# Giving the second item of the expert stage its own buffers and its own place in the order

## The edit

Item 1 (`NEXT`) gets a turned buffer `xT_next`, the turn bank `psT[:, 1]` and the output bank `psO[:, 1]`. On TensorE the halves of items 0 and 1 are interleaved, and `down(1)` leaves the loop; the rows of item 3 are turned inside it, ahead of its chunk 5. On ScalarE the copy `high_hT(1)` and on VectorE `low_hT(1)` move ahead of what waits for the sorted array and for `meta`. The three loops start at item 2 in place of item 1. The output of item 0 no longer has to leave its bank before `down(1)` starts.

```diff
--- before.py
+++ after.py
@@ -40,6 +40,7 @@
     DC = DM // P
     FC = F // P
     FFC = FF // P
+    ROWS_AT = 5
     GT = 3
     NG = TILES // GT
     GW = GT * P
@@ -215,7 +216,9 @@
         raw_late = x_sb[:, :, :].rearrange("p t d -> p (t d)")[:, 0:CHUNKS * CHUNK].rearrange("p (b n) -> p b n", b=CHUNKS)
-        xT, _, h_sb, hT = at_once([("xT", [P, 2, DM], F32R), ("x2T_rest", [P, 2 * DC * GW - 2 * DM], F32), ("h_sb", [P, F], F32), ("hT", [P, 2, F], F32R)])
+        xT, xT_next, _, h_sb, hT = at_once([("xT", [P, 2, DM], F32R), ("xT_next", [P, 2, DM], F32R),
+                                            ("x2T_rest", [P, 2 * DC * GW - 4 * DM], F32), ("h_sb", [P, F], F32),
+                                            ("hT", [P, 2, F], F32R)])
         x2T_even = sb("x2T_even", [P, 2, DC, GW], F32R)
         th = sb("th", [P, 2, GW])
         sb("h_sb_rest", [P, F - 2 * GW])
@@ -423,6 +426,16 @@
 
         def hid(b):
             return ps[:, b % 4, 0:GW]
+
+        NEXT = 1
+
+        def xT_of(t):
+
+            return (psT[:, 1, :], xT_next) if t is NEXT else (psT[:, 0, :], xT)
+
+        def y_bank(t):
+
+            return psO[:, 1, :] if t is NEXT else psO[:, 0, :]
 
         FIRST_TURNS = (4, 5, 7)
         TURNS = 4
@@ -1092,46 +1105,56 @@
                 else:
                     pe.wait_ge(first_landed[t], 16)
                 rows = xs_in if picked is None else picked
+                place, _ = xT_of(t)
                 for c in range(DC):
-                    mm = pe.transpose(psT[:, 0, c * P:(c + 1) * P], rows[:, c * P:(c + 1) * P], ident[:, :])
+                    mm = pe.transpose(place[:, c * P:(c + 1) * P], rows[:, c * P:(c + 1) * P], ident[:, :])
                 mm.then_inc(xs_trans, 1)
 
-            def up(t, first=False):
+            def expert_of(t):
                 e = pe.value_load(item_e_i[0:1, bass.ds(t, 1)], min_val=0, max_val=E - 1)
-                lo = pe.snap((e % 2) * (2 * SLOT))
+                return e, pe.snap((e % 2) * (2 * SLOT))
+
+            def up_half(t, n, lo, first=False):
+                _, rows_in = xT_of(t)
+                for px, pw in PASSES:
+                    if first and px == 1:
+                        pe.wait_ge(xT_ready, t + 1)
+                    for c in range(DC):
+                        mm = pe.matmul(psS[:, 0, n, :], rows_in[:, px, c * P:(c + 1) * P],
+                                       ring[:, bass.ds(lo + (pw * SLOT + c * F + n * 512), 512)],
+                                       start=(c == 0 and px + pw == 0), stop=(c == DC - 1 and px == 1))
+                mm.then_inc(h_psum, 1)
+
+            def up(t):
+                e, lo = expert_of(t)
                 pe.wait_ge(w_ready, e * CHUNKS + CHUNKS // 2)
-                if first:
-                    pe.wait_ge(xT_high, t + 1)
-                else:
-                    pe.wait_ge(xT_ready, t + 1)
+                pe.wait_ge(xT_ready, t + 1)
                 for n in range(F // 512):
-                    for px, pw in PASSES:
-                        if first and px == 1:
-                            pe.wait_ge(xT_ready, t + 1)
-                        for c in range(DC):
-                            mm = pe.matmul(psS[:, 0, n, :], xT[:, px, c * P:(c + 1) * P],
-                                           ring[:, bass.ds(lo + (pw * SLOT + c * F + n * 512), 512)],
-                                           start=(c == 0 and px + pw == 0), stop=(c == DC - 1 and px == 1))
-                    mm.then_inc(h_psum, 1)
+                    up_half(t, n, lo)
+
+            def hidden_half(t, n):
+                pe.wait_ge(h_ready, 2 * t + n + 1)
+                for c in range(4):
+                    f = n * 512 + c * P
+                    mm = pe.transpose(psS[:, 1, n, c * P:(c + 1) * P], h_sb[:, f:f + P], ident[:, :])
+                mm.then_inc(hT_psum, 1)
 
             def turn_hidden(t):
                 for n in range(F // 512):
-                    pe.wait_ge(h_ready, 2 * t + n + 1)
-                    for c in range(4):
-                        f = n * 512 + c * P
-                        mm = pe.transpose(psS[:, 1, n, c * P:(c + 1) * P], h_sb[:, f:f + P], ident[:, :])
-                    mm.then_inc(hT_psum, 1)
-
-            def down(t, first=False):
-                e = pe.value_load(item_e_i[0:1, bass.ds(t, 1)], min_val=0, max_val=E - 1)
-                lo = pe.snap((e % 2) * (2 * SLOT))
+                    hidden_half(t, n)
+
+            def down(t, first=False, between=None):
+                e, lo = expert_of(t)
                 pe.wait_ge(w_ready, (e + 1) * CHUNKS)
                 if not first:
                     pe.wait_ge(y_ready, t)
                 pe.wait_ge(hT_ready, 2 * t + 2)
+                place = y_bank(t)
                 for c in range(FC):
+                    if between is not None and c == ROWS_AT:
+                        turn_rows(between)
                     for px, pw in PASSES:
-                        mm = pe.matmul(psO[:, 0, :], hT[:, px, c * P:(c + 1) * P],
+                        mm = pe.matmul(place, hT[:, px, c * P:(c + 1) * P],
                                        ring[:, bass.ds(lo + (pw * SLOT + DC * F + c * DM), DM)],
                                        start=(c == 0 and px + pw == 0), stop=(c == FC - 1 and px == 1))
                 mm.then_inc(items_done, 1)
@@ -1185,13 +1208,25 @@
             pe.wait_ge(row0_ready, 1)
             turn_rows(0, first_rows[0])
             keep_warm(WARM_PICKED).then_inc(rows_warm, 1)
-            up(0, first=True)
-            turn_rows(1, first_rows[1])
-            turn_hidden(0)
-            up(1)
+            e, lo = expert_of(0)
+            pe.wait_ge(w_ready, e * CHUNKS + CHUNKS // 2)
+            pe.wait_ge(xT_high, 1)
+            up_half(0, 0, lo, first=True)
+            turn_rows(NEXT, first_rows[NEXT])
+            up_half(0, 1, lo)
+            e, lo = expert_of(NEXT)
+            hidden_half(0, 0)
+            pe.wait_ge(w_ready, e * CHUNKS + CHUNKS // 2)
+            pe.wait_ge(xT_ready, NEXT + 1)
+            up_half(NEXT, 0, lo)
+            hidden_half(0, 1)
+            up_half(NEXT, 1, lo)
             turn_rows(2, first_rows[2])
             down(0, first=True)
-            with pe.Fori(1, ITEMS - 2) as t:
+            turn_hidden(NEXT)
+            up(2)
+            down(NEXT, first=True, between=3)
+            with pe.Fori(2, ITEMS - 2) as t:
                 turn_hidden(t)
                 up(t + 1)
                 turn_rows(t + 2)
@@ -1471,7 +1506,8 @@
                 dve.wait_ge(xT_high, t + 1)
                 if not picked:
                     dve.tensor_copy(meta[:, bass.ds(t, 1), :].rearrange("p o x -> p (o x)"), xs_in[:, GATE:TOKEN + 1])
-                low_of(xT[:, 1, :], psT[:, 0, :], xT[:, 0, :]).then_inc(xT_ready, 1)
+                place, rows_in = xT_of(t)
+                low_of(rows_in[:, 1, :], place, rows_in[:, 0, :]).then_inc(xT_ready, 1)
 
             def low_hT(t):
                 for n in range(F // 512):
@@ -1486,7 +1522,7 @@
                     dve.wait_ge(y_stored, 16 * t)
                 dve.tensor_copy(y_sb[:, DM:YW], of_item(t, 1))
                 dve.wait_ge(items_done, t + 2)
-                dve.tensor_scalar(y_sb[:, 0:DM], psO[:, 0, :], of_item(t, 0), None, ALU.mult).then_inc(y_ready, 1)
+                dve.tensor_scalar(y_sb[:, 0:DM], y_bank(t), of_item(t, 0), None, ALU.mult).then_inc(y_ready, 1)
 
 
             def keep_tokens(g):
@@ -1544,8 +1580,11 @@
             low_xT(1, picked=True)
             low_hT(0)
             low_xT(2, picked=True)
+            low_hT(NEXT)
             copy_y(0, first=True)
-            with dve.Fori(1, ITEMS - 2) as t:
+            low_xT(3)
+            copy_y(NEXT)
+            with dve.Fori(2, ITEMS - 2) as t:
                 low_hT(t)
                 low_xT(t + 2)
                 copy_y(t)
@@ -1717,10 +1756,11 @@
 
             def high_xT(t):
                 act.wait_ge(xs_trans, t + 1)
-                act.activation(xT[:, 0, :], psT[:, 0, :], ACT.Copy).then_inc(xT_high, 1)
-
-            def relu(t):
-                for n in range(F // 512):
+                place, rows_in = xT_of(t)
+                act.activation(rows_in[:, 0, :], place, ACT.Copy).then_inc(xT_high, 1)
+
+            def relu(t, halves=(0, 1)):
+                for n in halves:
                     act.wait_ge(h_psum, 2 * t + n + 3)
                     act.activation(h_sb[:, n * 512:(n + 1) * 512], psS[:, 0, n, :], ACT.Relu).then_inc(h_ready, 1)
 
@@ -1793,15 +1833,21 @@
             act.wait_ge(map_ready, 2)
             act.wait_ge(row0_ready, 1)
             high_xT(0)
-            relu(0)
-            high_xT(1)
+            relu(0, (0,))
+            high_xT(NEXT)
+            relu(0, (1,))
             high_hT(0)
             relu(1)
             high_xT(2)
+            high_hT(NEXT)
             act.wait_ge(x_scattered, 16 * TILES)
             load_rows(3)
+            relu(2)
```

(5 more changed lines are left out.)

## What the kernel has to compute

```python
# q, k, v: (4, 8, 576, 64); 2304 tokens of 512 after attention
scores = scale * q @ k.T
scores = where(scores >= max(scores) - tau, scores, -1e9)
x = softmax(scores) @ v                       # heads joined: (2304, 512)

logits = x @ w_gate                           # 8 experts, top 1
for e in range(8):                            # w1[e] 512x1024, w2[e] 1024x512
    mask = expert_idx == e
    out[mask] = gate_w[mask, None] * (np.maximum(x[mask] @ w1[e], 0.0) @ w2[e])

h = out @ w_in                                # 512x2048
return (h - np.tanh(h)) @ w_out               # 2048x512
```

## Baseline

| what | us |
|---|---|
| median of 3 executions | 1075.83 |
| lowest and highest | 1074.0 and 1076.73 |
| the profiled execution's own time | 1075.08 |
| its span | 1072.7 |
| TensorE matmuls busy (PE) | 1031.7 (96%) |
| GpSimd busy (POOL) | 743.2 (69%) |
| VectorE busy (DVE) | 697.5 (65%) |
| ScalarE busy (ACT) | 471.6 (44%) |
| PE's share of the chain that ended last | 90% |

### One profiled run, no edit

How to read it: one execution, slowest core, us unless ns; L and a number is a source line. 1 busy time by engine, 2 the same in 40 slices (tenths; PEclk the granted TensorE clock), 3 DMA queues, 4 the chain that set the end, 5 groups by cost and what they waited for, 6 DMA issues and landing times.

```text
span 1072.7 us, 18515 instructions
## 1 busy us (share of the span) xinstructions
PE 1031.7 (96%) x5928; PEld 875.1 (82%) x5929; DVE 697.5 (65%) x1530; ACT 471.6 (44%) x945; POOL 743.2 (69%) x634
## 2 busy tenths in 40 slices
PE   7899999999995899999999999999999999999997
PEld 6677877777764688888888888999999999999995
DVE  7688898888975222322333227997777878777775
ACT  6687877778762122222222224434333333433332
POOL 5576675756623858967899604888778788787785
PEclk9999999999998999999999999999999999999999
DMA  5555655655523635443556511010000100000000
GB/s 113 128 126 137 185 137 146 173 143 144 144 94 133 243 126 210 166 166 147 196 205 225 177 58 50 1 31 11 23 27 30 30 11 21 30 29 2 11 20 29
DMA packets 98183, 109.42 MB, mean 102 GB/s; under 512 B 62592, under 2 KB 62592, under 8 KB 97600
## 3 DMA queue, kind: packets, MB, share of 16 engines
q1 hardware_dynamic: 86880, 85.40, 27.2%
q10 hardware_dynamic: 8112, 12.88, 3.6%
q0 software_dynamic: 3120, 10.24, 2.5%
HBM read 67.42 MB, written 27.32 MB: 88 GB/s over the span
## 4 chain that ended last, share of the span: by engine, by line
PE 90%; POOL 4%; DVE 2%; issue 1%; ACT 1%; DMA 1%; SPq 0%; POOLq 0%; DVEq 0%; ACTq 0%
PE ps L1153 19%; PE ps L1168 18%; PE ps L1134 12%; PE ps L1112 11%; PE ps L909 8%; PE ps L973 7%; PE ps L948 6%; PE ps L1002 2%; PE ps L1122 2%; POOL x_sorted L792 2%; PE ps L884 1%; PE ps L959 1%; PE ps L1096 1%; POOL ring L652 1%; PE ps L1144 1%
## 5 line engine op out<-in xcount | busy, mean ns | idle before, releaser
L831 POOL TENSOR_SCALAR x_sb<-h_sq 128x384 f32<-128x384 f32 x96 | 148.5, 1547 | 8.1
L1134 PE MATMUL ps<-ring,hT 128*128 x600 | 144.7, 397 | 3.7 <-POOL ring L652 3.6
L1112 PE MATMUL ps<-ring,xT 128*128 x600 | 142.7, 393 | 1.0 <-DVE xT L1465 0.8
L644 POOL TENSOR_TENSOR ring<-x_sb,ring 128x2048 fp32r<-128x2048 f32 x30 | 138.1, 4603 | 2.5
L1134 PEld LDWEIGHTS ps<-ring,hT 128*128 128x128 f32 x600 | 112.0, 190 | 26.8 <-issue 4.2
L1112 PEld LDWEIGHTS ps<-ring,xT 128*128 128x128 f32 x600 | 110.8, 188 | 23.2 <-issue 1.4
L828 POOL TENSOR_SCALAR poly<-h_sq 128x384 f32<-128x384 f32 x96 | 57.6, 600 | 101.0 <-ACT h_sq L1757 94.0
L1229 DVE TENSOR_REDUCE neg_max<-ps 128x1 f32<-128x576 f32 x144 | 107.1, 753 | 26.0 <-PE ps L909 25.0
L1243 DVE SCALAR_TENSOR_TENSOR probs<-ps,thresh,probs 128x576 f32<-128x576 f32 x144 | 115.7, 812 | 4.4 <-ACT probs L1600 1.1
L909 PE MATMUL ps<-k_hl,q_dup 128*128 128x288 f32 (+1 forms) x640 | 116.7, 313 | 1.8 <-DVE probs L1243 1.6
L830 POOL TENSOR_TENSOR poly<-poly,h_sq 128x384 f32<-128x384 f32 x96 | 104.3, 1086 | 8.0
(11 more groups left out here) (188 smaller groups left out, 1784.8 us busy)
## 6 DMA issues: line engine op xcount, KB each, us to landing
x_sb<-in_moe_w_dram SPq DMA_DIRECT2D x26, 1024.0 KB, 6.0
q_dup<-q_dup SPq DMA_DIRECT2D x30, 288.0 KB, 3.1
y_ranked<-y_sb ACTq DMA_DIRECT2D x25, 256.5 KB, 3.5
x_sorted<-y_sb SPq DMA_DIRECT2D x12, 514.0 KB, 4.2
xs<-x_sorted ACTq DMA_DIRECT2D x22, 257.0 KB, 2.7
k_hl<-k_low SPq DMA_DIRECT2D x30, 160.0 KB, 2.5
v_in<-in_v_dram SPq DMA_DIRECT2D x32, 128.0 KB, 2.5
raw_early<-in_moe_w_dram SPq DMA_DIRECT2D x16, 256.0 KB, 3.3
```

Source lines behind the costliest of these rows:

```text
L644: pool.tensor_tensor(ring[:, low:low + CHUNK], raw, ring[:, high:high + CHUNK].bitcast(F32), ALU.subtract).then_inc(w_ready, 1)
L831: pool.tensor_scalar(is_large[:, b, :], h_sq[:, b, :], T_SQ, None, ALU.is_ge).then_inc(large_ready, 1)
L1112: mm = pe.matmul(psS[:, 0, n, :], xT[:, px, c * P:(c + 1) * P], ring[:, bass.ds(lo + (pw * SLOT + c * F + n * 512), 512)], start=(c == 0 a ...
L1134: mm = pe.matmul(psO[:, 0, :], hT[:, px, c * P:(c + 1) * P], ring[:, bass.ds(lo + (pw * SLOT + DC * F + c * DM), DM)], start=(c == 0 and p ...
```

## Timing with the edit

New time over old: 0.996, so close to no change.

| kernel | median us | lowest to highest | executions |
|---|---|---|---|
| before | 1075.46 | 1074.0 to 1076.73 | 6 |
| changed | 1071.28 | 1069.64 to 1071.88 | 6 |

The ratio is 0.996, with a 95% interval of 0.9947 to 0.9973: faster by about 4.2 us. The profiled execution of the changed kernel took 1070.7 us and has a span of 1068.9 us.

What follows compares the result with a forecast made beforehand. TensorE was taken as the busy engine at the start of the expert stage, losing time in four places. 1075.8 - 6.6 of losses removed + 0.5 of new wait = 1069.7 us, in a range of 1067.6 to 1072.2.

Steps and rivals of the forecast that it cites:

- The sum of the gains: TensorE losses up to `up(3)`: 0.80 + 0.64 + 3.59 + 1.6 = 6.6 us, so `up(3)` starts near 372.9 instead of 379.50.
- the new waits: TensorE at `down(2)`, held by item 2's hidden copy, together with item 4's rows through busy DMA queues: 0.5 us given back.
- the wait before `down(1)`: 3.59 us on TensorE, put down to GpSimd's split; claimed to come from item 1's turned hidden layer, ended by VectorE at 371.25.
- `down(1)` was slow because the clock had fallen: 24 matmuls of `down(1)` take 7.31 us against 5.70 in `up(3)`; the clock fell after idle time, costing 1.6 us.
- item 2's hidden part held behind the first store of y until 379.1: ScalarE holds item 2's hidden copy behind that store until 379.1, where TensorE wants `down(2)` at 378.8.
- The prediction's way to the other side: Item 4's rows or first store about 2 us late, clock drop 1.6 us more: about 1073.2 us; within 0.3%: chance 0.10.
- the rest would move up whole: Later stages: TensorE waits only 0.6 us in all to the end, and its own progress releases GpSimd's later splits.

## Review

### Why the prediction was right in its direction and too high in its gain

Forecast were 1069.7 us, 6.1 us less than before; measured 1071.28, 4.2 us less than the 1075.46 of the kernel before, measured beside it. The time lies in the upper part of the stated range of 1067.6 to 1072.2. The sum of the gains came out 0.7 us too low and the new waits 2.4 us too low; the first error hid part of the second, and the width of the range took up the rest.

**The main cause of the gain is the order of the copies.** ScalarE and VectorE stood at their waits for the sorted array and for item 0's gates, with the hidden copies of item 1 behind them, although those copies needed neither. With only these copies, and on ScalarE item 2's rectification, moved ahead in the kernel before, and no new buffer or bank, the time was 1071.08 us against 1074.61, so 3.5 of the about 4.2 us; in the traces the stretch from the first sorted store to item 4's first matmul fell from 52.28 to 48.28 us, and to 47.89 and 48.29 in two traces of the whole change.

**That the wait before `down(1)` was put down to the wrong engine: right.** The profile of the kernel before names GpSimd's weight split for the 3.59 us, and the prediction took VectorE's late hidden part instead. GpSimd's split runs on unchanged, from 362.64 to 371.81 us, while `down(1)` of the changed kernel starts in the middle of it, at 365.97.

**That `down(1)` was slow because the clock had fallen: right, and about the right size.** The forecast gave 1.6 us to it. With 24 idle turns put into the wait, and item 1 taken out of TensorE's loop for it, its 24 matmuls took 5.75 us instead of 7.31, the granted clock from 372 to 380 us was 1.00 instead of 0.82 of 2.4 GHz, and the time fell from 1074.84 to 1073.45 us. That it was not the first pass through the loop is shown by the kernel with the order of the copies alone: there `down(1)` was in that pass and took 5.73 us.

**The sum of what goes, 6.6 us: slightly low.** From the first matmul of item 0 to the turning of item 2's hidden layer it was 37.96 us before (340.75 to 378.71) and 30.70 after (341.19 to 371.89), 7.3 us less. An idle time in the trace counts only from the modelled end of the matmul ahead. After 5.70 us of `up(3)` the next turn starts 5.55 us behind its start, and after a turn of 0.60 us the next matmuls start 0.35 us behind it, so each wait is worth 0.15 to 0.3 us more than its row says.

**The new waits, put at 0.5 us: this is the term that failed.** They cost 2.9 us: the next stretch, from turning item 2's hidden layer to turning item 3's, took 12.25 us before (378.71 to 390.96) and 15.14 after (371.89 to 387.03). It has three parts.

- 1.8 us before `up(3)`. `up` starts 0.79 us after the hidden turn where nothing holds it, so at 372.68; it started at 374.50. VectorE's copy of the gate and token, 128x2, began at 370.64 and ended at 373.72, when GpSimd's instruction did. The prediction had VectorE ready in time because it took the copy for the short one it is; in the kernel before this copy took 1.11 us at the same place, off the path, and between 0.17 and 2.72 us elsewhere, which was there to be read. With two one-column copies in its place (at most 155 ns each) this wait was gone, and the time was 1069.17 us, 1.3 us below the 1070.44 of the changed kernel in another set, or 1.8 to 2.2 us by the traces.
- 0.3 us for the rows of item 4. Their load is issued once item 3's low part is there. The copy put it at 374.39, and the rows landed 5.9 us later, at 380.3.
- 0.8 us before `down(2)`, named issue. TensorE had just stood still for the rows, and the load of the item's expert into a register, which stands behind that wait, then has nothing to hide behind. With this load moved ahead of the wait and nothing else changed, `down(2)` started 0.41 us after the rows instead of 1.16. The prediction did not have this term at all.

The one new wait that the prediction did work out, item 2's hidden part held behind the first store of y until 379.1, was right in its time: the low part was ready at 379.36. In the changed kernel it was covered by the three others, and it showed (0.77 us) only when the copy no longer held up the rest.

The prediction's way to the other side, a wait of about 2 us that drops the clock once more, did not come: the three waits lay apart, the longest idle time was 1.58 us, and the granted clock was 1.00 from 372 to 390 us.

Together: 7.3 won, 2.9 given back, and 0.4 us that the later end of attention took in this trace, make 3.9 us at item 4, and from there to the end both kernels take 681.0 us within 0.1. That the rest would move up whole was right.

**The new buffer and the interleaving gained next to nothing as long as the gate copy was held up.** With both taken out of the changed kernel, `up(3)` started at 374.60 instead of 374.50 and the time was 1070.96 us. The copy ends with GpSimd's instruction, whether it starts at 370.64 or at 371.76. With one-column copies, buffer, bank and interleaving together are worth 1.65 us by the traces (46.06 against 47.71 us from the first sorted store to item 4) and 1.6 by the times (1069.17 and 1070.79, in two sets). The output bank is less clear: with the shared one, executions fell into two groups, near 1071.6 and near 1074, and the median of 11 was 1073.94. In two traces of the lower group nothing was lost; both are of executions in which TensorE came late to the wait, with a granted clock of 0.70 and 0.74 from 340 to 346 us, so that it was 1.66 and 1.43 us long instead of an estimated 2.8. With the wait filled by idle turns the upper group shrank from 8 of 11 to 3 of 12. A clock that falls after the longer wait may be behind it, or item 4's rows landing late, as in the trace with the filled wait (7.7 us against 5.8 and 6.2). No trace shows an execution of the upper group, so this stays open.

The fastest version joins the change with one-column copies, the hidden copies of item 2 moved ahead as well, and the register load ahead of the wait for rows: 1068.95 us, ratio 0.9944 (0.993 to 0.9957) to the kernel before. Against the change with the one-column copies alone, 1069.17 us, that is no difference that these runs resolve; by the traces it is 1.1 us (44.94 against 46.06).

### What to carry to other kernels

Ahead of buffers and banks, look at what stands behind each wait in the program of a helper engine: moving two copies ahead of a wait they did not need gave almost all of the gain here. When such a move brings work of two engines together that used to lie apart, look up how long each small instruction takes at its worst, not at its best; a spread as that of the gate copy, 0.17 to 2.72 us for the same shape, is a collision that is still off the path. And a wait on TensorE can cost twice, once as itself and once as a lower clock behind it, as the one of 3.59 us did here and those of up to 1.67 us did not; idle matmuls in it bring the second part back.

### What the runs showed of the hardware

- A VectorE copy of 128x2 float32 within SBUF is held up until the running GpSimd instruction ends: it took 0.17 us with GpSimd idle and up to 3.55 us with it busy (in the kernel before with the order of the copies alone). A copy of 128x1 took 0.14 to 0.16 us in every case, in the middle of GpSimd's instructions too. When GpSimd's next instruction follows at once, the copy can miss the gap: in the changed kernel it was waiting when one ended at 371.81, and got through only at 373.70. By the Trainium skill, page "VectorE: DVE Perf Modes", section "Mode 2×_2P — use both read ports for one tensor", a copy within SBUF takes both ports when its outermost dimension longer than one is even, or odd and equal in source and destination. The copy of two columns has such a dimension and was held up; the copy of one column has none and was not. Both agree with it.
- After 3.59 us of idle time, with a short one of 0.64 us ahead of it, TensorE's clock fell: the mean granted clock of the next 8 us was 0.82 of 2.4 GHz, so partly at 1.2 GHz. After idle times of 0.62 and 0.75 us, or of 1.58 to 1.67 us, the next matmuls ran at 2.4 GHz, with a granted clock of 1.00.
- A register load behind a wait at which TensorE has stood still delays the next matmuls by about 0.75 us. With one-column copies and item 2's hidden copies moved ahead, no idle time shows ahead of the turned rows, and the load still cost 0.9 us (1.25 us from the rows to `down(2)`, and 0.35 with the load ahead of the wait). In the loop of the kernel before, where no wait shows, it was 0.35 us too (385.05 to 385.40).
